# Chunks of up to 388 rows across batches, with zeros between the batches, in place of half batches

**Profile.** One profiled execution on the slowest core, in us unless ns is written; L12 is line 12 of the kernel. 1 busy time (PEld: TensorE's weight loads), 2 busy tenths in 40 slices (PEclk: granted clock), 3 DMA queues, 4 the chain that ended last, 5 costly groups with the idle time before them and its releaser, 6 DMA issues.

```text
span 433.2 us, 10214 instructions
## 1 busy us (share of the span) xinstructions
PE 418.6 (97%) x3680; PEld 384.8 (89%) x3680; DVE 317.1 (73%) x1109; ACT 275.7 (64%) x885; POOL 86.6 (20%) x121
## 2 busy tenths in 40 slices
PE   7879999699999999999999999999999999999997
PEld 5557689698899989998889988998889999999997
DVE  5978969768966788288994788378894778457750
ACT  3867883957668754587767854487666954276132
POOL 2142659620002300050000500032000320023000
PEclk9999999979999999999999999999999999999999
DMA  8873220002112002300223002120211000000002
GB/s 296 313 264 92 73 76 2 0 2 73 42 53 75 2 6 72 127 2 2 76 64 101 2 3 74 58 71 2 75 50 67 2 2 2 28 29 2 0 17 94
DMA packets 24274, 25.84 MB, mean 60 GB/s; under 512 B 6048, under 2 KB 18336, under 8 KB 24224
## 3 DMA queue, kind: packets, MB, share of 16 engines
q1 hardware_dynamic: 23696, 24.93, 17.8%
q10 hardware_dynamic: 528, 0.26, 0.2%
HBM read 20.47 MB, written 4.72 MB: 58 GB/s over the span
## 4 chain that ended last, share of the span: by engine, by line
PE 78%; DVE 13%; ACT 5%; issue 2%; DMA 1%; DVEq 0%; ACTq 0%
PE bank L1019 20%; PE bank L1020 20%; PE bank L1021 20%; PE bank L993 6%; PE bank L946 5%; PE bank L962 5%; PE bank L1072 2%; DVE gate L864 2%; DVE conv L806 2%; ACT conv L593 1%; DVE wide_all L712 1%; DVE probs_all L712 1%; DVE wide_all L744 1%; ACT bank L584 1%; DMA k_all<-k_t 1%
## 5 line engine op out<-in xcount | busy, mean ns | idle before, releaser
L1019 PE MATMUL bank<-g_hi,w_hi 128*128 128x288 f32 x384 | 115.9, 302 | 0.0
L1020 PE MATMUL bank<-g_lo,w_hi 128*128 128x288 f32 x384 | 113.3, 295 | 0.0
L1021 PE MATMUL bank<-g_hi,w_lo 128*128 128x288 f32 x384 | 113.1, 295 | 0.0
L475 POOL TENSOR_TENSOR g_lo<-conv,g_hi 128x288 fp32r<-128x288 f32 x64 | 52.9, 828 | 287.6 <-ACT g_hi L606 287.5
L1019 PE MATMUL bank<-x_hi,w_hi 128*128 128x290 f32 (+1 forms) x352 | 105.2, 299 | 3.5 <-issue 3.5
L806 DVE SCALAR_TENSOR_TENSOR conv<-bank,taps,conv 128x288 f32<-128x288 f32 (+1 forms) x128 | 65.6, 514 | 55.7 <-ACT conv L593 55.4
L1020 PE MATMUL bank<-x_lo,w_hi 128*128 128x290 f32 (+1 forms) x352 | 105.2, 299 | 0.0
L1021 PE MATMUL bank<-x_hi,w_lo 128*128 128x290 f32 (+1 forms) x352 | 104.8, 298 | 0.0
L1019 PEld LDWEIGHTS bank<-g_hi,w_hi 128*128 128x128 f32 x384 | 72.2, 188 | 0.2 <-POOL g_lo L475 0.2
L1020 PEld LDWEIGHTS bank<-g_lo,w_hi 128*128 128x128 f32 x384 | 72.3, 188 | 0.0
L1021 PEld LDWEIGHTS bank<-g_hi,w_lo 128*128 128x128 f32 x384 | 72.2, 188 | 0.0
(11 more groups left out here) (63 smaller groups left out, 592.4 us busy)
## 6 DMA issues: line engine op xcount, KB each, us to landing
w_raw<-panels SPq DMA_DIRECT2D x12, 512.0 KB, 6.3
y_t<-y_sb SPq DMA_DIRECT2D x32, 144.0 KB, 1.7
q_tile<-q_t SPq DMA_DIRECT2D x16, 256.0 KB, 3.1
v_tile<-v_tiles SPq DMA_DIRECT2D x16, 256.0 KB, 2.8
k_all<-k_t SPq DMA_DIRECT2D x15, 256.0 KB, 3.8
q_tile<-q_t SPq DMA_DIRECT2D x4, 128.0 KB, 2.9
k_all<-k_t SPq DMA_DIRECT2D x4, 128.0 KB, 3.0
v_tile<-v_tiles SPq DMA_DIRECT2D x4, 128.0 KB, 2.6
```

The costliest lines, as they stand in the source:

```text
L475: pool.tensor_tensor(g1_lo[:, m, :], conv[n % DEPTH][:, :], g1_hi[:, m, :], ALU.subtract).then_inc(g1_lo_done, 1)
L1019: pe.matmul(out, w_hi[:, p, col:col + P], hi(k), start=start, stop=False)
L1020: pe.matmul(out, w_hi[:, p, col:col + P], lo(k), start=False, stop=False)
L1021: last = pe.matmul(out, w_lo[:, p, col:col + P], hi(k), start=False, stop=stop)
```

**Starting point.**

| what | before |
|---|---|
| median of 3 runs | 434.57 us (434.03 to 435.16) |
| profiled execution, its time | 435.01 us |
| profiled execution, its span | 433.2 us |
| TensorE busy | 418.6 us (97%) |
| VectorE busy | 317.1 us (73%) |
| ScalarE busy | 275.7 us (64%) |
| GpSimd busy | 86.6 us (20%) |
| chain that ended last, PE share | 78% |

**Computes.**

```python
# 4 batches, 8 heads of 64, 576 rows, window 128; model 512, wide 1024
scores = q @ k.T * 64 ** -0.5 - slope[head] * abs(rel)       # only where 0 <= rel < 128
x = softmax(scores) @ v                                      # -> (batch, 576, 512)
h = relu(x @ moe_w_in)                                       # 1024 wide
c = sum(moe_conv_w[k] * h[row + k - 1] for k in range(3))    # zeros outside the batch
x = (h * sigmoid(c)) @ moe_w_out                             # 512
c2 = sum(moe2_conv_w[k] * x[row + k - 4] for k in range(5))  # causal, zeros ahead of the batch
y = (sigmoid(c2) * (x @ moe2_w_val)) @ moe2_w_out
```

**Change tried.** The rows of all four batches are laid on one line, with four zero rows between two batches (2,316 positions). Six chunks of 382, 388, 388, 384, 388 and 386 positions cut that line; a chunk can hold the end of one batch and the beginning of the next. Attention's output now goes into a window of rows for one chunk, and rows that were made past the chunk's end, with two that it read, are copied to the beginning of the window by GpSimd. The zero rows make the borders of both convolutions, so every chunk handles full widths, and the history is placed for every chunk. The slots of attention are dealt to five chunks: 8, 6, 6, 8 and 6 of them. The plain float32 rows move to another place of SBUF.

```diff
-HALF = SEQ // 2
-READ = HALF + 2
-CHUNKS = 2 * BATCH
+
+
+
+EDGES = (0, 382, 770, 1158, 1542, 1930, 2316)
+CHUNKS = len(EDGES) - 1
+WIDEST = max(hi - lo for lo, hi in zip(EDGES, EDGES[1:]))
...
+PITCH = SEQ + LEFT
+assert EDGES[-1] == BATCH * PITCH - LEFT
...
-FIRST_SLOTS, FIRST_CLOSE = (1, 3, 5, 7), DOWN0
-EVEN_SLOTS, EVEN_CLOSE = (12, 14, 16, 18), 20
-ODD_SLOTS, ODD_CLOSE = (10, 12, 14, 16, 18, 20), 22
+RUN_END = (28, 40, 52, 68, ALL_STEPS, ALL_STEPS)
+
+
+
+SLOTS = {0: ((1, 3, 5, 7, 12, 14, 16, 18), 19),
+         1: ((10, 12, 14, 16, 18, 20), 22),
+         2: ((10, 12, 14, 16, 18, 20), 22),
+         3: ((8, 10, 12, 14, 16, 18, 20, 22), 23),
+         4: ((10, 12, 14, 16, 18, 20), 22)}
...
+WINDOW_TILES = (FIRST // PAIRS,) + tuple(n // PAIRS for n in RUN_END[:-1])
+
+
+def row_of(tile):
+    return PITCH * (tile // TILES) + P * (tile % TILES)
+
+
+def window_end(w):
+    tile = WINDOW_TILES[w]
+    return row_of(tile) if tile % TILES else PITCH * (tile // TILES)
+
+
+ROWS = max(window_end(w) - EDGES[w] + 1 for w in range(1, CHUNKS))
...
-        x_hi = place("x_hi", [P, KM, SEQ], F32R)
-        x_raw_at = top[0]
-        x_lo = place("x_lo", [P, KM, SEQ], F32R)
-        x_raw = nc.alloc_sbuf_tensor_at("x_raw", [P, KM, SEQ], F32, offset=base + x_raw_at)
+        x_hi = place("x_hi", [P, KM, ROWS], F32R)
+        x_lo = place("x_lo", [P, KM, ROWS], F32R)
...
+        def width(c):
+            return EDGES[c + 1] - EDGES[c]
+
+        def window_of(tile):
+            return next(w for w, end in enumerate(WINDOW_TILES) if tile < end)
+
+        def rows_at(tile):
+
+            return row_of(tile) - EDGES[window_of(tile)] + 1
+
+        def carry_of(w):
+
+            return width(w - 1), window_end(w - 1) - EDGES[w - 1] + 1
+
+        def zeros_of(w):
+
+            first = 0 if w == 0 else WINDOW_TILES[w - 1]
+            return [rows_at(tile) + TAIL for tile in range(first, WINDOW_TILES[w]) if tile % TILES == FULL]
+
+        def carried(w):
+
+            return sum(2 + 2 * len(zeros_of(n)) for n in range(2, w + 1))
+
+        def pieces_of(c):
+
+            found = []
+            for b in range(BATCH):
+                lo, hi = max(EDGES[c], PITCH * b), min(EDGES[c + 1], PITCH * b + SEQ)
+                if lo < hi:
+                    found.append((lo - EDGES[c], hi - EDGES[c], lo - LEFT * b))
+            return found
+
+        def stores_through(n, r):
+
+            return sum(16 * len(pieces_of(i // KM)) for i in range(r, n, Y_RING))
...
+            pool.memset(x_raw[:, :, 0:1], 0.0).then_inc(zeros_set, 1)
+            pool.memset(history[1][:, :, :], 0.0).then_inc(zeros_set, 1)
...
+            def carry(w):
+
+                lo, hi = carry_of(w)
+                pool.wait_ge(up_done, KW * w)
+                for rows in (x_hi, x_lo):
+                    pool.tensor_copy(rows[:, :, 0:hi - lo], rows[:, :, lo:hi]).then_inc(rows_carried, 1)
+                for at in zeros_of(w):
+
+                    pool.wait_ge(rows_carried, carried(w - 1) + 2)
+                    for rows in (x_hi, x_lo):
+                        pool.memset(rows[:, :, at:at + LEFT].bitcast(F32), 0.0).then_inc(rows_carried, 1)
...
+                if 0 < c < LAST and j == KW:
+                    carry(c + 1)
...
             def tile_rows(tile):
-                b, t = tile // TILES, tile % TILES
-                w = width_of(t)
+                w = width_of(tile % TILES)
                 act.wait_ge(mixed, PAIRS * (tile + 1))
-
-                reach(act, up_done, 2 * KW * b)
-                act.copy(x_hi[:, :, P * t:P * t + w],
+                if window_of(tile) > 1:
+                    act.wait_ge(rows_carried, carried(window_of(tile)))
+                at = rows_at(tile)
...
             def keep_history(c, m):
 
-                n = KM * (c // 2) + m
-                if c % 2 == 0:
-                    dve.tensor_copy(history[:, m, :], banks[m][:, HALF:LEFT + HALF]).then_inc(history_kept, 1)
+                if c == 0:
+                    dve.wait_ge(zeros_set, 2)
                 else:
-                    dve.wait_ge(history_kept, n + 1)
-                    dve.tensor_copy(banks[m][:, 0:LEFT], history[:, m, :]).then_inc(history_placed, 1)
+                    dve.wait_ge(history_kept, KM * (c - 1) + m + 1)
+                dve.tensor_copy(banks[m][:, 0:LEFT], history[(c - 1) % 2][:, m, :]).then_inc(history_placed, 1)
+                if c < LAST:
+                    w = width(c)
+                    dve.tensor_copy(history[c % 2][:, m, :], banks[m][:, w:w + LEFT]).then_inc(history_kept, 1)
...
             def up(c, m):
-                b, half = c // 2, c % 2
-                at, bank = first_row(half), up_bank(c, m)
+                bank, read = up_bank(c, m), width(c) + 2
                 if m == 0:
 
-                    tiles_left(TILES * b + (3 if half == 0 else TILES))
-                    if c == 1:
+                    tiles_left(WINDOW_TILES[c])
+                    if c == 0:
+                        pe.wait_ge(zeros_set, 1)
+                    elif c == 1:
                         pe.wait_ge(seam_split, 1)
+                        pe.wait_ge(zeros_set, 2 + 2 * len(zeros_of(1)))
+                    else:
+                        pe.wait_ge(rows_carried, carried(c))
...
-                        last = pe.matmul(banks[bank][:, 0:READ], w_raw[:, P_IN + k, m * P:m * P + P],
-                                         x_raw[:, k, at:at + READ], start=first, stop=final)
+                        last = pe.matmul(banks[bank][:, 0:read], w_raw[:, P_IN + k, m * P:m * P + P],
+                                         x_raw[:, k, 0:read], start=first, stop=final)
                     else:
                         if c == 1 and m % 2 == 0:
                             pe.wait_ge(w_in_split, m // 2 * P_OUT + k + 1)
-                        last = product(banks[bank][:, 0:READ], lambda k: (P_IN + k, m * P),
-                                       lambda k: x_hi[:, k, at:at + READ], lambda k: x_lo[:, k, at:at + READ],
+                        last = product(banks[bank][:, 0:read], lambda k: (P_IN + k, m * P),
+                                       lambda k: x_hi[:, k, 0:read], lambda k: x_lo[:, k, 0:read],
...
-                    last = product(banks[m][:, LEFT:LEFT + HALF], lambda k: (P_OUT + k // 2, k % 2 * MODEL + m * P),
-                                   lambda k: g1_hi[:, k, :], lambda k: g1_lo[:, k, :], [k],
+                    last = product(banks[m][:, LEFT:LEFT + w], lambda k: (P_OUT + k // 2, k % 2 * MODEL + m * P),
+                                   lambda k: g1_hi[:, k, 0:w], lambda k: g1_lo[:, k, 0:w], [k],
```

More of the change, by code:

```diff
@@ L53 @@
 FIRST = 12
-FIRST_SLOTS, FIRST_CLOSE = (1, 3, 5, 7), DOWN0
-EVEN_SLOTS, EVEN_CLOSE = (12, 14, 16, 18), 20
-ODD_SLOTS, ODD_CLOSE = (10, 12, 14, 16, 18, 20), 22
+RUN_END = (28, 40, 52, 68, ALL_STEPS, ALL_STEPS)
+SLOTS = {0: ((1, 3, 5, 7, 12, 14, 16, 18), 19),
[4 rows of a table added]
 PLAIN = 3
 IDLE = (14, 6)
-SEAM = SEQ - READ
+WINDOW_TILES = (FIRST // PAIRS,) + tuple(n // PAIRS for n in RUN_END[:-1])
[5 more added lines that the diff above has]
+ROWS = max(window_end(w) - EDGES[w] + 1 for w in range(1, CHUNKS))
+PLAIN_ROWS = PLAIN * P + 1
+SEAM = EDGES[1]
 DEPTH = 4
 Y_RING = 3
-ARENA = 53100
+ARENA = 56700
 PANEL = 1024
@@ L134, in attention_and_gated_convolutions @@
         probs_t = [place(f"probs_t{r}", [P, 4 * P]) for r in range(T_RING)]
[L136 to L140, removed]
-        x2_lo_at = top[0]
[L142 to L148, removed]
+        g1_hi = place("g1_hi", [P, KW, WIDEST], F32R)
+        g1_lo = place("g1_lo", [P, KW, WIDEST], F32R)
+        history = [place(f"history{r}", [P, KM, LEFT]) for r in range(2)]
+        gate2 = place("gate2", [P, KM, WIDEST])
+        x2_hi = place("x2_hi", [P, KM, WIDEST], F32R)
+        x2_lo_at = top[0]
+        x2_lo = place("x2_lo", [P, KM, WIDEST], F32R)
+        g2_hi = place("g2_hi", [P, KM, WIDEST], F32R)
+        g2_lo = place("g2_lo", [P, KM, WIDEST], F32R)
+        conv = [place(f"conv{r}", [P, WIDEST]) for r in range(DEPTH)]
+        y_sb = [place(f"y_sb{r}", [P, WIDEST]) for r in range(Y_RING)]
+        distance = nc.alloc_sbuf_tensor_at("distance", [P, SEEN], F32, offset=base + top[0] - 4 * 2 * P)
         wide_all = nc.alloc_sbuf_tensor_at("wide_all", [P, RING, 4 * P], F32, offset=base + x2_lo_at)
-        assert RING * 4 * P <= 3 * KM * HALF
+        x_raw = nc.alloc_sbuf_tensor_at("x_raw", [P, KM, PLAIN_ROWS], F32, offset=base + x2_lo_at + 4 * RING * 4 * P)
+        assert RING * 4 * P + KM * PLAIN_ROWS <= 3 * KM * WIDEST
         banks = [psum(f"bank{n}", [P, 512]) for n in range(8)]
@@ L169, in attention_and_gated_convolutions @@
         w_in_split = sem("w_in_split")
+        zeros_set = sem("zeros_set")
+        rows_carried = sem("rows_carried")
         seam_rounded = sem("seam_rounded")
@@ L294, in down_of @@
             n = j - DOWN0
-            if c == 0 and n < KM:
-                return n % 2, n // 2
```

(93 more changed lines are left out.)

20 lines of the change are left out of this document (11 added, 9 removed).

**Predicted.** TensorE was taken as the bound: split matmuls 28 us less, the wider plain chunk 5 us more, leaving 23 us; against that 7 us of waits and 0.5 us of tail. Likeliest 419 us, range 408 to 434 us.

**Effect.** Change in run time: +0.72%.

The changed kernel takes 437.73 us, the median of eight runs (435.78 to 438.39), beside 433.91 us before on the same chip. The ratio is 1.0072 with a 95% interval of 1.0048 to 1.0097: 0.7% slower. The forecast was 419 us with a range of 408 to 434 us. Measured again on a second chip the ratio is 1.0069 (1.0047 to 1.0090).

The account below looks back on a forecast made before the run.

Parts of the forecast that it names:

- What bounds the kernel: Whole kernel: TensorE is the bound, busy for 97% of the span, its matmuls following without a gap in dense stretches.
- a floor of the split product, probably its weight load, which more columns would fill: Split matmuls: 12.5 ns of 133.3 ns is a floor; 1,632 wider matmuls instead of 2,208 save 28 us.
- a fixed 12.5 ns on every matmul: Split matmuls: the 12.5 ns is a fixed cost of each matmul, time near 430 us; no chance of its own.
- The plain product's 122 ns a pass: First chunk's plain float32 records: 244 ns for two passes of 290 columns, so a record adds about 2 ns.
- The rival with 1.1 cycles per column: Split matmuls: the 12.5 ns belongs to columns, fewer matmuls save about 3 us, kernel 440 us; slower had chance 0.10.
- The plain product: First chunk: widening from 290 to 384 columns, 64 records of two passes, costs 5 us.
- The waits: TensorE: new waits where attention closes in the first and fourth chunks, existing losses at 52 to 92 us stay; 7 us together.
- the copies of rows: Carried rows between chunks: they add GpSimd work off the path; no separate size given.

**Why the prediction was wrong.**

**The main cause.** The change came out 0.7% slower (437.73 against 433.91 us) because fewer and wider matmuls save next to nothing here, and the wider first chunk had to take in twice the attention, which its other engines did not finish in time. A split matmul takes 133.3 ns with 290 columns and 177.8 ns with 388, so its time follows its columns. What is left to win by width was outweighed in the first chunk: with seven chunks and four attention slots in the first one, the kernel took 433.42 us; with the same seven chunks and eight slots in the first, as the change has, it took 439.10 us. With the eight slots TensorE waits for ScalarE and VectorE: between 50 and 100 us it was busy for 43.3 us instead of 46.8, at a mean granted clock of 0.93 instead of 1.00. Between the profiled executions of the kernel before and the change, TensorE's idle time grew by 3.3 us, and its products of the gated convolutions, plain and split together, became 1.8 us shorter. The clock is no part of the loss in that pair, as 24 split matmuls ran at the low clock before the change and 11 after it. No run kept the six chunks of the change and gave the first one fewer slots, so the price of the slots is carried over from the seven chunks.

**What bounds the kernel: right.** TensorE was named as the bound, and VectorE and ScalarE had 6 and 14 us less work after the change without any gain in time.

**The step that failed: "a floor of the split product, probably its weight load, which more columns would fill".** The prediction saw 133.3 ns for 290 columns, took 120.8 ns of it for the columns and the rest as room under a floor, and counted 1,632 matmuls at one cycle a column plus 2 ns: 266 us against 294, a gain of 28 us. Measured, a column costs 0.454 ns (1.09 cycles) and the rest 1.6 ns. The distances between the starts of the split matmuls add up to 300.8 us before and 294.0 us after, a gain of 6.8 us. Of it 2.7 us is 5,952 fewer columns at 0.454 ns, about 1 us is the 576 matmuls that fell away, and about 1 us is less time at the low clock (24 matmuls that took 107 ns more each, against 11 that took 144 ns more). The remaining 2 us are under 2 ns a matmul and were not traced to a cause. There is a floor, but with the matmuls of the last chunk cut into 194 and into 130 columns it showed at 111 ns, the same for both, that is below what 288 columns need. The prediction's other rival, a fixed 12.5 ns on every matmul, would give 174 ns for 388 columns and 93 ns for 194, and the runs have 177.8 and 110 ns. The Trainium skill, "TensorE: Matmul & The Clock Gate", section "LDWEIGHTS (loading the stationary operand)", puts a weight load at the number of columns over 1.2 in ns, an estimate of 107 ns for 128 columns; the 111 ns between starts lie near it, though the record of one load lasts 190 ns, and by that rule the weight load would not have made a floor of 133 ns. Its section "Back-to-back issue gap" gives columns / 2.4 + 2.5 ns as the gap of an isolated matmul at full clock, by estimate 164 ns for 388 columns; the 177.8 ns measured in this dense stream differ from it, and the measurement decides.

**The reading was open, and the evidence for it was thin.** Two widths that differ by two columns (288 and 290) cannot tell a slope from a floor. The plain product's 122 ns a pass showed only that a record costs little, not that a column of a split matmul costs one cycle. The rival with 1.1 cycles per column was named and given 440 us. Its mechanism is the one that the runs showed, and a slower kernel should have had more than its chance of one in ten. That its time came near has some luck in it: it took 3 us from the split matmuls, 5 us for the plain product and 4 us for the waits, where 6.8, 5.0 and 3.3 us were measured.

**The plain product: right.** The first chunk's up product, one plain float32 product, widens by 94 columns, and the prediction put that at 5 us. The records now stand 323 ns apart instead of 244, and they add up to 20.9 us instead of 15.9. But these rows left the split products, where they had cost about 4.2 us (94 columns in 96 matmuls), so the move itself costs under 1 us.

**The waits: half of the places were right, the size too high.** The prediction put 7 us on new waits, at the end of the first and of the fourth chunk, and held that what the kernel before lost between 52 and 92 us would stay. TensorE's idle time rose by 3.3 us only. New are 1.9 us ahead of the second chunk's input and 0.9 us in the fourth chunk, both foreseen, 2.9 us in the first chunk ahead of the attention slot behind the up product, which was not, and about 1 us in shorter waits. Gone are the 3.45 us that the kernel before lost ahead of its first value product. With the slot behind the up product moved by one beat its wait shrank to 1.8 us, and the kernel took 436.59 us, no clear gain.

**What was left out: the line itself.** The prediction called the copies of rows off the path and counted the zero rows among its columns, but it gave the line as such no cost. With eight chunks on the line, nearly the old widths and the old slots, the kernel took 436.83 us, 2.7 us above the kernel before beside it. The copies did not make TensorE wait (9.3 us idle against 10.1), but the extra positions are columns of nearly every product, 1.6 us, and 2.3 us more are spread over its matmuls without a cause that these runs show. Going on from these eight chunks to the seven, with wider chunks and other slots, took 3.4 us off, the eight slots in the first chunk put 5.7 us on, and from there the change itself, with six chunks and a first chunk of 382, measured 1.7 us less on the same chip. By this ladder width helps a little, the line eats that gain, and the crowded first chunk makes the loss. The steps between numbers of chunks change more than one thing each, so what they give to width is an estimate; the step from four to eight slots changes the dealing of slots alone, though that of the later chunks with it.

**What to carry to other kernels.**

Before a kernel is rebuilt for fewer and wider matmuls, measure the distance between starts at two widths that lie far apart; a distance at one width does not tell a floor from a slope, and 288 columns were past the floor here. When a chunk is widened, look at what else must be done before the next chunk can begin: here it pulled four more attention slots into a stretch in which VectorE was then busy for 45.2 of 50 us (42.1 with four slots) and TensorE had no product to put between. A wait of 2 to 3 us there can cost more than itself. Behind the 2.9 us in the first chunk 11 split matmuls ran 319 ns apart instead of 175, some 1.6 us more. This did not come behind every wait: 1.9 us ahead of the second chunk were followed by a granted clock of 1.00 in one profiled execution and of 0.60 in another. So two profiled executions are compared with their clocks beside them.

**What the runs showed that was not expected.**

At full clock a column costs more than a cycle, at the low clock it does not. In the kernel before, while the granted clock is at 0.50, these rows stand 240 ns apart (1.92 us in eight steps), which is 288 columns at 1.2 GHz with nothing added:

```profile
87.72 0.44 PE L1020 MATMUL bank<-x_lo,w_hi 128*128 128x288 f32 x1
...
89.64 0.44 PE L1019 MATMUL bank<-x_hi,w_hi 128*128 128x288 f32 x1
```

At 2.4 GHz the same matmul takes 133 ns, 13 ns over its columns. Reading the upper halves of the words as bfloat16 took off 4 of 177 ns for 386 columns. So the excess is neither a fixed number of cycles for a matmul nor the float32r format alone; what it is was not settled.

Float32r matmuls of 130 and of 194 columns, each with its own weight load of 128 columns, stood at the same 111 ns. By estimate pieces under about 240 columns (111 / 0.454) therefore cost as much as 240, and cutting a wide matmul into such pieces costs time in this stream.
